# Attention before two feed-forward layers: TensorE takes the attention steps two at a time

### What is the reference?

```python
def _attn_ref(q, k, v, n_sink, window):
    B, H, S, D = q.shape
    scale = 1.0 / np.sqrt(D)
    scores = scale * np.matmul(q, k.transpose(0, 1, 3, 2))
    pos = np.arange(S)
    is_sink = pos[None, :] < int(n_sink)
    rel = pos[:, None] - pos[None, :]
    in_window = (rel >= 0) & (rel < int(window))
    scores = np.where(is_sink | in_window, scores, -1000000000.0)
    scores = scores - np.max(scores, axis=-1, keepdims=True)
    a = np.exp(scores)
    a = a / (np.sum(a, axis=-1, keepdims=True) + 1e-09)
    return np.matmul(a, v).astype(np.float32)

def _moe_ref(x, w_in, w_out):
    h = x @ w_in
    return ((h * np.clip(h + 3.0, 0.0, 6.0) / 6.0) @ w_out).astype(np.float32)

def _moe2_ref(x, w_in, w_out):
    h = x @ w_in
    return ((h * (1.0 / (1.0 + np.exp(-1.702 * h)))) @ w_out).astype(np.float32)

def reference(**kwargs):  # attention, heads joined to (B*S, H*D), _moe_ref, _moe2_ref
    ...
```

### What was edited?

The stages of attention run once per group of two steps. On TensorE a group has both steps' scores, then both steps' side transposes with one signal, then both steps' transposes, then both steps' values products with one signal. The denominators, the inversion, the widening, the copy of the sides and the normalisation each become one operation per group. Each step's mask, exponential and copy of the transposed exponentials stay single. The rings of probabilities and of transposed probabilities are deeper, the sides, denominators and inverses have two slots of two steps. The side transposes of group g wait until g groups are normalised, where those of step s waited for s - 1 steps.

```diff
-    PROBS_RING = 4
+    PROBS_RING = 6
...
-    P_LAG, W_LAG, T_LAG, S_LAG, S_COPY_LAG, V_LAG, X_LAG = 2, 2, 3, 3, 4, 4, 5
+    T_LAG, D_LAG, S_LAG, V_LAG, X_LAG = 2, 2, 4, 4, 6
+    assert BODY % PROBS_RING == 0 and BODY % 4 == 0 and NB % 2 == 0
...
-        probs_T = attn("probs_T", [P, 2, 2, 2 * P], F32)
-        sides = attn("sides", [P, 2, 2 * P], F32)
+        probs_T = attn("probs_T", [P, 4, 2, 2 * P], F32)
+        sides = attn("sides", [P, 2, 2, 2 * P], F32)
         neg_max = attn("neg_max", [P, PROBS_RING, 2], F32)
         total = attn("total", [P, PROBS_RING, 2], F32)
         unused = attn("unused", [P, 2], F32)
-        denominator = attn("denominator", [P, 2, 2], F32)
-        inverse = attn("inverse", [P, 2, P], F32)
+        denominator = attn("denominator", [P, 2, 2, 2], F32)
+        inverse = attn("inverse", [P, 2, 2, P], F32)
...
+        def both_sides(lo):
+            return psum[:, 6:8, P + lo:3 * P]
+
+        def both_outs():
+            return psum[:, 6:8, 0:P]
...
-        def of_parity(it, k):
+        def groups(it, k):
             return it * (BODY // 2) + k // 2
+
+        def group_slot(k):
+            return k // 2 % 2
+
+        def ring(k):
+            return k % BODY % PROBS_RING
+
+        def two_steps(lag, stage_of):
+            def stage(it, k):
+                if k % 2:
+                    for j in (k - 1, k):
+                        stage_of(it, j)
+            return lag, stage
+
+        def once_a_group(lag, stage_of):
+            def stage(it, k):
+                if k % 2:
+                    stage_of(it, k - 1)
+            return lag, stage
...
             def widen(it, k):
-                s = steps(it, k)
-                pool.wait_ge(inverted, s + 1)
-                if due(s - 1):
-                    pool.wait_ge(sides_ready, s - 1)
+                g = groups(it, k)
+                pool.wait_ge(inverted, g + 1)
+                if due(g - 1):
+                    pool.wait_ge(sides_ready, g - 1)
                 pool.sem_inc(widen_begun, 1)
-                pool.tensor_copy(inverse[:, k % 2, :].rearrange("p (h d) -> p h d", h=2),
-                                 denominator[:, k % 2, :].unsqueeze(2).to_broadcast([P, 2, DH])).then_inc(widened, 1)
+                pool.tensor_copy(inverse[:, group_slot(k), :, :].rearrange("p k (h d) -> p (k h) d", h=2),
+                                 denominator[:, group_slot(k), :, :].rearrange("p k h -> p (k h)").unsqueeze(2)
+                                 .to_broadcast([P, 4, DH])).then_inc(widened, 1)
...
-            pipelined(pool, [(W_LAG, widen), (0, split_next_pair), (0, early_weights)], peel_last=True)
+            pipelined(pool, [once_a_group(D_LAG, widen), (0, split_next_pair), (0, early_weights)], peel_last=True)
...
+            def exps(it, k, h):
+                act.wait_ge(masked, 2 * steps(it, k) + h + 1)
+                tile = probs[:, ring(k), 0:WIDTH[BLOCK(k)], h]
+                act.activation(tile, tile, ACT.Exp, bias=neg_max[:, ring(k), h:h + 1], scale=-1.0,
+                               accum_out=total[:, ring(k), h:h + 1]).then_inc(exps_ready, 1)
...
-            pipelined(act, [(S_COPY_LAG, sides_to_sbuf), (T_LAG, transposed_to_sbuf), (1, exps)],
-                      between=lambda s: split_x(0, 0, range(s, s + 1)) if s < DB else None)
+            def first_exp(it, k):
+                exps(it, k, 0)
+
+            def last_exp(it, k):
+                exps(it, k, 1)
+
+            pipelined(act, [once_a_group(S_LAG, sides_to_sbuf), once_a_group(0, first_exp), once_a_group(T_LAG, transposed_to_sbuf),
+                            once_a_group(0, last_exp), once_a_group(0, lambda it, k: first_exp(it, k + 1)),
+                            once_a_group(0, lambda it, k: last_exp(it, k + 1))],
+                      between=lambda s: split_x(0, 0, range(2 * s, 2 * s + 2)) if s < 2 else None)
...
             def denominators(it, k):
-                s = steps(it, k)
-                dve.wait_ge(exps_ready, 2 * s + 2)
-                if due(s - 1):
-                    dve.wait_ge(widened, s - 1)
-                dve.tensor_scalar(denominator[:, k % 2, :], total[:, k % PROBS_RING, :], 1e-9, None, op0=ALU.add,
+                g = groups(it, k)
+                dve.wait_ge(exps_ready, 4 * g + 4)
+                if due(g - 1):
+                    dve.wait_ge(widened, g - 1)
+                dve.tensor_scalar(denominator[:, group_slot(k), :, :], total[:, ring(k):ring(k) + 2, :], 1e-9, None, op0=ALU.add,
                                   op1=ALU.add, accum_out=unused[:, 0:1]).then_inc(denominators_ready, 1)
 
             def invert(it, k):
-                dve.wait_ge(denominators_ready, steps(it, k) + 1)
-                dve.reciprocal(denominator[:, k % 2, :], denominator[:, k % 2, :]).then_inc(inverted, 1)
+                dve.wait_ge(denominators_ready, groups(it, k) + 1)
+                dve.reciprocal(denominator[:, group_slot(k), :, :], denominator[:, group_slot(k), :, :]).then_inc(inverted, 1)
...
             def normalise(it, k):
-                dve.wait_ge(out_ready, steps(it, k) + 1)
+                dve.wait_ge(out_ready, groups(it, k) + 1)
                 token = PAIR(k) * SEQ + BLOCK(k) * P
                 flat = x_all[:, :, :].rearrange("p j t -> p (j t)")
                 at = (it + k // BODY) * TOKENS + token
-                dve.tensor_tensor(flat[:, bass.ds(at, P)], out_at(k), sides[:, k % 2, P:2 * P], ALU.mult
-                                  ).then_inc(x_copied, 1)
+                dve.tensor_tensor(flat[:, bass.ds(at, 2 * P)].rearrange("p (k t) -> p k t", k=2), both_outs(),
+                                  sides[:, group_slot(k), :, P:2 * P], ALU.mult).then_inc(x_copied, 1)
...
             def sides_to_sbuf(it, k):
-                if k % 2:
+                if group_slot(k):
                     return
-                dve.wait_ge(sides_ready, steps(it, k) + 1)
-                if due(steps(it, k) - 1):
-                    dve.wait_ge(out_ready, steps(it, k) - 1)
+                g = groups(it, k)
+                dve.wait_ge(sides_ready, g + 1)
+                if due(g - 1):
+                    dve.wait_ge(x_copied, g - 1)
                 at = 0 if CUT[BLOCK(k)] else P
-                dve.tensor_copy(sides[:, k % 2, at:2 * P], sides_at(k, at, 2 * P)).then_inc(sides_copied[0], 1)
+                dve.tensor_copy(sides[:, 0, :, at:2 * P], both_sides(at)).then_inc(sides_copied[0], 1)
...
-            pipelined(dve, [(X_LAG, normalise), (2, denominators), (S_COPY_LAG, sides_to_sbuf),
-                            (T_LAG, transposed_to_sbuf), (0, lambda it, k: mask(0, it, k)), (2, invert),
-                            (0, lambda it, k: mask(1, it, k))], peel_last=True,
-                      between=lambda s: split_x(0, 0, range(s, s + 1)) if s < DB else None)
+            pipelined(dve, [once_a_group(X_LAG, normalise), once_a_group(0, lambda it, k: mask(0, it, k)),
+                            once_a_group(0, lambda it, k: mask(1, it, k)), once_a_group(S_LAG, sides_to_sbuf),
+                            once_a_group(0, lambda it, k: mask(0, it, k + 1)), once_a_group(D_LAG, denominators),
+                            once_a_group(0, lambda it, k: mask(1, it, k + 1)), once_a_group(D_LAG, invert),
+                            once_a_group(T_LAG, lambda it, k: transposed_to_sbuf(it, k + 1))], peel_last=True,
+                      between=lambda s: split_x(0, 0, range(2 * s, 2 * s + 2)) if s < 2 else None)
...
             def transposes(it, k):
                 if isinstance(it, int) and steps(it, k) == 0:
                     pe.wait_ge(masks_ready, 1)
-                if due(of_parity(it, k)):
-                    pe.wait_ge(T_copied[k % 2], of_parity(it, k))
+                if due(groups(it, k)):
+                    pe.wait_ge(T_copied[k % 2], groups(it, k))
                 for h in range(2):
                     pe.wait_ge(exps_ready, 2 * steps(it, k) + h + 1)
                     for j, (_, _, column) in enumerate(WHOLE[BLOCK(k)]):
                         last = pe.transpose(transposed_at(k, 2 * P)[:, h, j * P:(j + 1) * P],
-                                            probs[:, k % PROBS_RING, column:column + P, h], identity[:, :])
+                                            probs[:, ring(k), column:column + P, h], identity[:, :])
                 last.then_inc(transposed, 1)
 
             def side_transposes(it, k):
-                if isinstance(it, int) and steps(it, k) == 0:
+                g = groups(it, k)
+                if isinstance(it, int) and g == 0:
                     pe.wait_ge(sides_cleared, 2)
-                pe.wait_ge(widened, steps(it, k) + 1)
-                if due(steps(it, k) - 1):
-                    pe.wait_ge(x_copied, steps(it, k) - 1)
-                if CUT[BLOCK(k)]:
-                    pe.transpose(psum[0:2 * SINKS, 6 + k % 2, P:2 * P],
```

(104 more changed lines are left out.)

### Where does the old version spend its time?

One profiled execution on the slowest core, in us unless ns is written; L12 is line 12 of the kernel. 1 busy time (PEld: TensorE's weight loads), 2 busy tenths in 40 slices (PEclk: granted clock), 3 DMA queues, 4 the chain that ended last, 5 costly groups with the idle time before them and its releaser, 6 DMA issues.

```text
span 636.6 us, 9727 instructions
## 1 busy us (share of the span) xinstructions
PE 621.9 (98%) x3328; PEld 509.5 (80%) x3328; DVE 240.4 (38%) x665; ACT 224.9 (35%) x486; POOL 159.6 (25%) x155
## 2 busy tenths in 40 slices
PE   5999999999999999999999999999999999999996
PEld 3777777888888888888888888888888888888884
DVE  4777877322233222233333542222432224322222
ACT  5677776544332222233222332222322223222221
POOL 7677753444400000004666660000000000000000
PEclk9999999999999999999999999999999999999999
DMA  6243211322200000001322220000010000100001
GB/s 233 79 159 115 94 58 66 100 100 99 87 13 2 0 2 0 1 0 33 99 99 99 66 67 0 1 1 0 2 66 1 1 1 0 66 0 0 0 0 67
DMA packets 9229, 29.84 MB, mean 47 GB/s; under 512 B 1072, under 2 KB 1392, under 8 KB 9200
## 3 DMA queue, kind: packets, MB, share of 16 engines
q1 hardware_dynamic: 9200, 29.46, 13.6%
HBM read 26.31 MB, written 3.15 MB: 46 GB/s over the span
## 4 chain that ended last, share of the span: by engine, by line
PE 96%; issue 1%; POOL 1%; DVE 1%; ACT 0%; DVEq 0%; POOLq 0%; ACTq 0%
PE psum L745 14%; PE psum L746 14%; PE psum L747 14%; PE psum L776 7%; PE psum L773 7%; PE psum L774 7%; PE psum L772 7%; PE psum L777 7%; PE psum L778 7%; PE psum L725 4%; PE psum L687 4%; PE psum L700 3%; PE psum L713 1%; PE psum L729 1%; PE psum L711 1%
## 5 line engine op out<-in xcount | busy, mean ns | idle before, releaser
L745 PE MATMUL psum<-x_split,weights 128*128 128x512 f32 x384 | 149.6, 390 | 0.0
L747 PE MATMUL psum<-x_split,weights 128*128 128x512 f32 x384 | 149.4, 389 | 0.0
L746 PE MATMUL psum<-x_split,weights 128*128 128x512 f32 x384 | 149.4, 389 | 0.0
L645 DVE TENSOR_TENSOR gated_split<-gated,gated_split 128x512 fp32r<-128x512 f32 x96 | 74.8, 780 | 181.9 <-ACT gated_split L514 181.9
L514 ACT ACTIVATE gated_split<-gated 128x512 fp32r<-128x512 f32 x96 | 60.7, 632 | 190.9 <-PE psum L778 95.7
L745 PEld LDWEIGHTS psum<-x_split,weights 128*128 128x128 f32 x384 | 72.1, 188 | 15.1 <-issue 0.2
L746 PEld LDWEIGHTS psum<-x_split,weights 128*128 128x128 f32 x384 | 72.2, 188 | 14.9
L747 PEld LDWEIGHTS psum<-x_split,weights 128*128 128x128 f32 x384 | 72.0, 188 | 14.9
L419 POOL TENSOR_TENSOR weights<-stage,weights 128x1024 f32 x28 | 70.8, 2527 | 41.0 <-ACT weights L519 38.2
L776 PE MATMUL psum<-weights,gated_split 128*128 128x512 f32 x192 | 74.8, 390 | 0.8 <-DVE gated_split L645 0.8
L777 PE MATMUL psum<-weights,gated_split 128*128 128x512 f32 x192 | 74.7, 389 | 0.0
(11 more groups left out here) (63 smaller groups left out, 693.7 us busy)
## 6 DMA issues: line engine op xcount, KB each, us to landing
stage<-w SPq DMA_DIRECT2D x32, 512.0 KB, 3.3
raw<-qk SPq DMA_DIRECT2D x7, 776.0 KB, 4.6
values<-v_keys SPq DMA_DIRECT2D x8, 384.0 KB
out<-y_stage SPq DMA_DIRECT2D x12, 256.0 KB, 2.1
raw<-qk SPq DMA_DIRECT2D x1, 264.0 KB, 3.2
raw<-qk SPq DMA_DIRECT2D x2, 128.0 KB, 2.2
raw<-qk SPq DMA_DIRECT2D x1, 256.0 KB, 3.4
sink_values<-v_sinks SPq DMA_DIRECT2D x8, 4.0 KB
```

Of the source, the lines that this page charges most:

```text
L645: dve.tensor_tensor(gated_split[:, f % 2, 1, :], gated[:, f % 2, :], gated_split[:, f % 2, 0, :].bitcast(F32), ALU.subtract).then_inc(g_re ...
L745: pe.matmul(h, w_high_d, x_split[:, 0, d, :], start=d == 0, stop=False)
L746: pe.matmul(h, w_high_d, x_split[:, 1, d, :], start=False, stop=False)
L747: last = pe.matmul(h, w_low_d, x_split[:, 0, d, :], start=False, stop=d == DB - 1)
```

### How fast was the old version?

| | before |
|---|---|
| time, median of three runs | 638.63 us (637.36 to 639.39) |
| the profiled execution's own time | 638.49 us |
| its span in the trace | 636.6 us |
| PE (TensorE matmul) busy | 621.9 us (98%) |
| PEld (TensorE weight load) busy | 509.5 us (80%) |
| DVE (VectorE) busy | 240.4 us (38%) |
| ACT (ScalarE) busy | 224.9 us (35%) |
| POOL (GpSimd) busy | 159.6 us (25%) |

### Faster or slower?

Faster: a run takes 1.1% less time than it did.

The kernel after takes 631.29 us (median of four runs, 629.98 to 632.29) against 638.0 us before; the ratio is 0.9887, 95% interval 0.9868 to 0.9906. It is faster by some 7 us. The profiled execution took 632.29 us with a span of 630.5 us, where before had 638.49 and 636.6.

The account below looks back on a forecast made before the run. TensorE's instruction stream was taken to set the pace in attention (busy 19.85 of 20 us). Sum: 10 - 4 - 1.5 = 4.5 us, so 638.6 becomes 634.1 us, range 628.5 to 640 us.

Parts of the forecast that it names:

- The gross gain: TensorE in attention: groups of two halve the switches between pieces, saving 0.21 us a step, some 10 us over 48 steps.
- The small operations: VectorE, ScalarE and GpSimd in attention: all the change saves them is off the path unless they come to bind.
- New waits in the steady loop: Side transposes need every earlier group's normalisation: a stall of 0.1 to 0.25 us a group, 2.4 to 6 us over 24.
- GpSimd, which the forecast suspected at the turn of the loop: GpSimd's long weight subtraction and rounding between two widenings at each turn: some of the stalls expected there, not sized separately.
- Fill and drain: Start and end of the attention pipeline: whole groups fill and drain later, about 1 to 2 us together.

### Why was the prediction right?

The forecast was 634.1 us, faster, within 628.5 to 640 us, from a gain of 10 us less 4 us of new waits and 1.5 us of a longer fill and drain. The kernel became faster, by about 7 us: from 638.0 to 631.3 us (ratio 0.9887, 0.9868 to 0.9906).

**The main cause: TensorE changes the form of its matmuls half as often.** The scores use 64 rows of the array, the transposes all 128 by 128, the values products 64 columns, and at each passage from one form to another the weight loads pause for 0.12 to 0.17 us, with no wait behind it. Before there were 36 such passages in the 12 steps of one turn of the loop, after 18, the pauses fell from 5.01 to 2.97 us, and a turn from 23.68 to 21.40 us. Over three turns the pauses fell by 6.96 us and the length by 7.73 us; from the first scores to those of the last two steps the trace is 93.39 - 84.80 = 8.6 us shorter. That the passage itself costs this was shown by one redundant transposition a group: between two values products it made the kernel 4.85 us slower than among other transposes (639.71 and 634.86 us), with a pause on either side of it and no wait. The passage from side transposes to feed-forward products, both 128 by 128, shows no pause (at 107.05 and 107.16 us in the trace before), while that from scores to values products, neither of them transposes, shows 0.14 us; so it is the form that matters, and not whether the work is a transposition or which data it reads. These traces give 0.13 us as the mean price of a passage. The Trainium skill has a mechanism for it in "TensorEngine Tiling (Array Packing)", Key Properties: changing the tiling mode drains TensorE. The pauses agree with it; no row here shows the drain itself.

**The gross gain** was forecast as 0.21 us a step, 10 us in 48 steps. Over three turns the loop became 7.73 us shorter, 0.21 us a step, and 0.19 us a step in the turn read row by row. The term was right to a tenth; over the whole stretch where TensorE sets the pace, 8.6 us came of it.

**The small operations** were said to be off the path. Right but for about a microsecond: with the denominators, inversions, widenings, copies of the sides and normalisations split into one per step again, on TensorE's order of after, the kernel took 632.47 us, 1.2 us more.

**New waits in the steady loop** were sized at 2.4 to 6 us, for side transposes that wait for the group before to be normalised. That was too much: what the pauses hold beyond 0.17 us each is 0.29 us a turn, about 1.2 us in four turns, and it stands before the values products, which wait for the copy of the sides, not before the side transposes. (Against the 0.12 us usual at that passage it is 0.42 us a turn, 1.7 us in four.) The forecast hadn't compared the scores of two steps with the normalisation. The scores cover it, but barely, by 0.20 us at the closest in the turn read (the normalisation ends at 60.68 us, the side transposes begin at 60.88 us). In a kernel where one step's scores stood there in place of two, that wait did appear, 0.35 us at the row read, and with 18 more changes of form a turn that kernel took 648.51 us. GpSimd, which the forecast suspected at the turn of the loop, held nothing up there.

**Fill and drain** were sized at 1 to 2 us together, and this was too little: the start became 0.3 us shorter, but the end of attention became 4.1 us longer (13.02 to 17.13 us, from the last two steps' scores to the second feed-forward product). It isn't the length of the pipeline. The schedule puts two blocks of the split of x ahead of a normalisation in VectorE's queue; they wait for ScalarE's last exponentials, the side transposes wait for the normalisation, and TensorE stands for 4.14 us. Behind that its granted clock is 0.56 for 3 us, near the lower level. With all four blocks put behind that normalisation the idle time is 0.83 us, the clock stays at 1.00, and the kernel takes 625.61 us, 5.7 us below the kernel after. The two misses cancelled by luck. Up to the last two steps' scores the forecast had 10 - 4 = 6 us, where 8.6 us came; for the rest it had 1.5 us of loss, where 4.1 us came. The difference, 4.5 us, is the forecast's own sum. With the loss at the end as forecast, the kernel would have taken an estimated 2.6 us less, 628.7 us, only just inside the range.

**Not explained:** 1.4 us of the 6.1 us between the two profiled executions lie behind the last copy of the output (3.98 and 2.63 us to the end), where the code is the same and other kernels of this study show 2.6 to 3.6 us. About 0.6 us separate the difference of the profiles from that of the medians. Both are within the spread of the runs, 2.3 us for the kernel after. These 2 us, and not the terms of the sum, separate 631.3 from the 634.1 us forecast, with the 0.3 us of the start and a median of the kernel before that was 0.6 us lower beside the kernel after (638.0 for 638.6 us).

### What carries over to other kernels?

Where TensorE sets the pace and alternates between short pieces that use the array in different forms (64 rows, 128 by 128, 64 columns), look at the weight loads: a pause of 0.1 to 0.2 us at every passage with no wait named is paid per passage, and doing each piece for two steps at a time halves it, if what lies between two dependent pieces still covers the engines' round trip. After regrouping a pipeline, read the queues at its end anew: work placed between stages by step number may now stand in front of what TensorE waits for, and an idle time there costs its own length and, if it is long, the clock behind it (4.14 us did, 0.83 us did not). Judge the gain by the weight loads; the busy time of the matmuls was 99% in both kernels between 25 and 45 us.

### What did the hardware show beyond what was expected?

- A single 128x128 transposition between products that use 64 columns costs a group 0.14 us for itself (three turns take 66.49 us with it among other transposes and 64.02 us without it: 2.47 us in 18 groups) and 0.26 us for two changes of form: one passage costs about as much as the work.
- After 4.14 us without a load TensorE ran 3 us with a granted clock of 0.56, and the loads of eight transposes took 1.72 us instead of 1.03 us. With an idle time of 0.83 us at the same place the clock did not fall.
- In the first 12 to 17 us of every profiled execution two score loads take 0.29 to 0.34 us where later they take 0.19 us, and the pause before a score load is 0.33 us in place of 0.17 us, though the clock column reads 1.00 there. When this ends differs between executions with the same code there (after 17.5 us in one, before 15.7 us in another), and the score loads that follow differ by 1.4 us (17.13 and 15.73 us). Why it ends when it does stays open.
- The idle time at the end of attention stood in all five kernels that place the split of x two blocks at a time, the kernel after among them: 3.7 to 4.5 us without a load. Behind it the granted clock stood near half of full speed, its lower level, for some 3.5 us in two of the profiled executions (0.91 as the mean of 20 us) and for some 7 us in three (0.83). So two kernels with the same end of attention can differ there: with the small operations split again the stretch from the last two steps' scores to the second feed-forward product took 18.72 us, with the longer time at the low clock, where the kernel after took 17.13 us. The lengths of turns told above hold none of this.
